# Moving weight and w_out loads behind the last v of the first batch in a fused attention and MoE kernel

## The chip, the cores and the metric

One core of a Trainium2 chip runs the whole program in one launch. The metric is the device time of that core in microseconds (us). The kernel before takes 601.93 us, the median of three runs (601.91 to 602.63).

The core has five engines that run side by side, each through its own list of instructions in order: TensorE (PE in the profile, with its weight loads as PEld), VectorE (DVE), ScalarE (ACT), GpSimd (POOL) and SyncE (SP). They wait for each other on semaphores. In this kernel SP issues every DMA transfer, one after the other, on one queue.

## The reference

Three stages follow one another (shapes: q, k, v are 4 batches x 8 heads x 576 tokens x 64; the model width is 512):

```python
# attention, per batch and head
out_d  = softmax(scale * mean4(q) @ mean4(k).T) @ mean4(v)       # pooled by 4, then repeated 4 times
out    = repeat(out_d, 4) + softmax(where(|i-j| < 4, scale * q @ k.T, -1e9)) @ v
x      = heads side by side                                      # 2304 tokens x 512
# gated feed-forward, d_ff = 1536
x      = (sigmoid(x @ w_gate) * (x @ w_val)) @ w_out
# soft mixture of experts, 8 experts x 4 slots, hidden width 1024
logits = x @ phi
slots  = softmax(logits, over tokens).T @ x
slots  = relu(slots[e] @ w1[e]) @ w2[e]  for each expert e
y      = softmax(logits, over slots) @ slots
```

## The kernel before, in words

Attention works on 16 pairs of heads, four pairs to a batch. For pair p the steps are: `Q0 Q1 K0 K1` (TensorE turns q and k, ScalarE copies them), `pool_Q pool_K pool_V` (GpSimd sums groups of four), `S0 S1` (local scores), `Sd` (pooled scores), `mx0 mx1` and `mxd` (VectorE, maxima), `ex` and `exd` (ScalarE, exponentials), `norm norm_d` (VectorE), `PT0 PT1 PT2` (TensorE turns the local probabilities; ScalarE copies PT0 and PT2, VectorE PT1), `PdT0 PdT1` (the same for the pooled ones, both copied by ScalarE), `PVd` (pooled output), `PV0 PV1 PV2` (local output; VectorE adds the pooled one and writes x into `xraw`). The tile `vloc` of the local v, `qtok`, `ktok` and `v4` exist once, so each is loaded again only when its readers are done.

The feed-forward products work on 18 tiles of 128 tokens, in three chunks of 512 columns, `gate` and `val` for each. Each product is made of three passes over split values: x and the weights are each split into a high part (`xs` on ScalarE, `w_hi` on ScalarE) and a rest (`xs` on VectorE, `w_lo` on VectorE). The weights come as twelve pieces of 512 KB: pieces 0 and 1 are gate's chunk 0, 2 and 3 are val's chunk 0, 4 to 7 are chunk 1, 8 to 11 are chunk 2. A piece that is not there blocks ScalarE at its `w_hi` (L636), and the first tile's product waits for the `w_lo` of its own pieces (L940).

w_out comes in twelve pieces of 256 KB for the step `WT` (TensorE turns one, ScalarE copies it) and `GP` (its product with phi); four stages in `xraw` hold them, so piece f + 4 is loaded when `WT` f is done (L496 to L499, L558).

`program_steps` (L57) writes one order of steps by hand, and every engine walks this same order, doing its own part of each step. The `head` is made of five turns: two that start up, one with FIRST_TURNS' last string (turn 0), HEAD_TURN for turns 1 and 2, LAST_TURN for turn 3. A step marked + belongs to the next pair (++ the one after that). In turn p (1 or 2) the order is: scores of pair p+1, `w_hi` p, the probabilities of pair p, `PVd` p, `pool_V` p+1, Q and K of pair p+2, `w_lo` p, and `PV` of pair p. The `body` begins with the list `start` (L68) and goes on with the feed-forward products, the other attention pairs strewn between them.

SP walks the order too (`sync_step`, L547): `pool_V` p makes it wait for GpSimd's pooled v and load v of pair p+1; `Q1` p and `K1` p make it load q and k of pair p+1; `PV2` p makes it load the local v of pair p+1, in six transfers. Beside these, L1147 to L1158 load weight pieces 0 to 2 after `S1` of pair 0, 3 to 5 after `PV2` of pair 0, 6 to 8 and 9 to 11 after `PV2` of pairs 1 and 2.

Of the kernel before, what the change touches and what calls it, by code (L numbers as in the profile page):

```python
# [30 lines left out]
               PV0 PV1 PV2""")  # L31
HEAD_TURN = """S0+ S1+ w_hi norm norm_d PT0 PT1 PT2 mx0+ mx1+ PdT0 PdT1 Sd+ PVd pool_V+ Q++ ex+ K++ mxd+ exd+ w_lo
               PV0 PV1 PV2"""
LAST_TURN = """S0+ S1+ w_hi norm norm_d PT0 PT1 PT2 PdT0 PdT1 w_lo PVd w_hi w_hi PV0 PV1 PV2"""

UNITS = ("Q0", "Q1", "K0", "K1", "S0", "S1", "Sd", "PdT0", "PdT1", "PVd", "PT0", "PT1", "PT2", "PV0", "PV1", "PV2",
         "WT", "GP", "GS", "TR", "LG", "LS", "ELT", "SL")
# [19 lines left out]
def program_steps(tiles, chunks, groups, batch_tokens, pairs, heads_of, w_pieces, wo_pieces):  # L57

    turns = [*zip((-2, -1, 0), FIRST_TURNS)] + [(p, HEAD_TURN) for p in range(1, heads_of - 1)] + \
            [(heads_of - 1, LAST_TURN)]
    head = attention_steps(turns, 0, heads_of + 1)
    done = set(head)
    att = [s for s in attention_steps([(p, TURN) for p in range(heads_of - 2, pairs)], heads_of, pairs) if s not in done]
    f0 = sum(s[0] == "GP" for s in head)
    split = {name: sum(s[0] == name for s in head) for name in ("w_hi", "w_lo")}
    start = [("xs", 0), ("WT", f0), ("WT", f0 + 1)]  # L68
    for n in range(split["w_lo"], 8):
        if n >= split["w_hi"]:  # L70
            start.append(("w_hi", n))
        if n < 6:
            start.append(("w_lo", n))
    start += [("mx0", heads_of), ("mx1", heads_of)]
    att = [s for s in att if s not in start]


    t0 = tiles - 3
    ff = [(name, (i, c)) for i in range(t0) for c in range(chunks) for name in ("gate", "val")]
    ff += [(name, (i, 0)) for i in range(t0, tiles) for name in ("gate", "val")]  # L80
    for c in range(1, chunks):
        ff += [("gate", (t0, c)), ("val", (t0, c)), ("gate", (t0 + 1, c)), ("gate", (t0 + 2, c)), ("val", (t0 + 1, c)),
               ("val", (t0 + 2, c))]
    place_of = {s: n for n, s in enumerate(ff)}


    after = {n: [] for n in range(len(ff) + 12)}

    def put(n, *steps):
        after[n] += steps  # L90


    marks = [(0, 3)]
    for b in range(1, pairs // heads_of):
        first_tile = b * batch_tokens // P
        k = att.index(("PV2", heads_of * (b + 1) - 1)) + 1
        marks.append((k, place_of[("gate", (first_tile, 0))] - 3))
    marks.append((len(att), marks[-1][1]))
    for (k0, n0), (k1, n1) in zip(marks, marks[1:]):
        for k in range(k0, k1):  # L100
            put(n0 + (k - k0) * (n1 - n0) // max(k1 - k0, 1), att[k])

    for n in range(6, w_pieces):
        if n >= 8:
            put(n // 2 - 4, ("w_hi", n))
        put(n // 2 - 3, ("w_lo", n))

    for f in range(f0, wo_pieces):
        n = f - f0 + 1
        if f >= f0 + 2:  # L110
            put(n - 1, ("WT", f))
        put(n, ("GP", f))
        if f % 4 == 3:
            put(n + 1, ("GS", f // 4))
    for i in range(1, tiles):

        put(place_of[("gate", (i, 0))] - 2 if i < t0 else place_of[("gate", (t0 - 1, 0))] + i - t0, ("xs", i))
    for i in range(t0):
        for c in range(chunks):
            put(place_of[("val", (i, c))] + 1, ("TR", (i, c)))  # L120
    for g, (first, size) in enumerate(groups):
        n = place_of[("val", (first + size - 1, chunks - 1))]
        if first + size < t0:
            for at, name in ((2, "LG"), (3, "LS"), (5, "ELT"), (6, "SL")):
                put(n + at, (name, g))

    last_c, g = chunks - 1, len(groups) - 3
    n = place_of[("gate", (t0, 0))]
    for at, *those in ((1, ("LG", g)), (2, ("LS", g)), (3, ("ELT", g), ("TR", (t0, 0)), ("SL", g)), (5, ("TR", (t0 + 2, 0)))):
        put(n + at, *those)  # L130
    for c in range(1, last_c):
        n = place_of[("gate", (t0, c))]
        put(n + 2, ("TR", (t0, c)))
        put(n + 5, ("TR", (t0 + 2, c)))
    n = place_of[("gate", (t0, last_c))]
    for at, *those in ((2, ("TR", (t0, last_c))), (3, ("LG", g + 1)), (4, ("LS", g + 1), *[("TR", (t0 + 1, c)) for c in range(chunks)]),
                       (5, ("ELT", g + 1), ("LG0", g + 2), ("TR", (t0 + 2, last_c)), ("SL", g + 1)),
                       (6, ("LG", g + 2)), (7, ("LS", g + 2)), (8, ("ELT", g + 2)), (9, ("SL", g + 2))):
        put(n + at, *those)
    body = []  # L140
    for n, s in enumerate(ff):
        body.append(s)
        body += after[n]
    for n in range(len(ff), len(ff) + 12):
        body += after[n]
    return head, start + body
# [36 lines left out]
def build(nc, q, k, v, w_gate, w_val, w_out, phi, w1, w2, out):  # L183
# [26 lines left out]
    FK = FF // P  # L210
# [16 lines left out]
    head, body = program_steps(TILES, FC, GROUPS, S, PAIRS, HP, len(w_pieces), FK)  # L227
# [12 lines left out]
    with ctx:  # L240
# [3 lines left out]
        def sem(name):  # L244
            return ctx.enter_context(nc.semaphore(name))
# [71 lines left out]
        WO_STAGES = KT  # L317
# [50 lines left out]
        w_hi = sem("w_hi")  # L368
        w_lo = sem("w_lo")
# [60 lines left out]
        def wait_unit(eng, s):  # L430
            eng.wait_ge(unit_ready, at[s][0] + 1)
# [57 lines left out]
        def load_pieces(sp, of):  # L489
            for i in of:  # L490
                c, m, kk = w_pieces[i]
                src = (w_gate, w_val)[m][kk * P:(kk + WK) * P, c * CW:(c + 1) * CW].rearrange("(k p) n -> p k n", p=P)
                sp.dma_start(w_views(i)[0], src).then_inc(w_in[i], 16)


        def load_wo_piece(sp, f):  # L496
            if f >= WO_STAGES:
                wait_unit(sp, ("WT", f - WO_STAGES))
            sp.dma_start(wo_stage[f % WO_STAGES], w_out[f * P:(f + 1) * P, :]).then_inc(wo_in[f % WO_STAGES], 16)  # L499
# [47 lines left out]
        def sync_step(sp, s):  # L547
            name, arg = s
            if name == "Q1" and arg + 1 < PAIRS:
                wait_unit(sp, s)  # L550
                load_pair_qk(sp, arg + 1, "q")
            elif name == "K1" and arg + 1 < PAIRS:
                wait_unit(sp, s)
                load_pair_qk(sp, arg + 1, "k")
            elif name == "PV2" and arg + 1 < PAIRS:
                wait_unit(sp, s)
                load_v_local(sp, arg + 1)
            elif name == "WT" and arg + WO_STAGES < FK:  # L558
                load_wo_piece(sp, arg + WO_STAGES)
            elif name == "pool_V" and arg + 1 < PAIRS:  # L560
                sp.wait_ge(vd_done, arg + 1)
                load_v_pooled(sp, arg + 1)
# [577 lines left out]
        @block.sync  # L1140
        def _(sp):
            load_pair_qk(sp, 0, "q")
            load_pair_qk(sp, 0, "k")
            for f in range(2):
                load_wo_piece(sp, f)
            sp.dma_start(phi_sb[:, :, :], phi.rearrange("(k p) s -> p k s", p=P)).then_inc(phi_in, 16)
            for s in head:  # L1147
                sync_step(sp, s)
                if s == ("K1", 0):
                    load_v_pooled(sp, 0)  # L1150
                    for f in range(2, WO_STAGES):
                        load_wo_piece(sp, f)
                    load_v_local(sp, 0)

                if s == ("S1", 0):
                    load_pieces(sp, range(0, 3))
                if s[0] == "PV2" and s[1] < 3:
                    load_pieces(sp, range(3 * s[1] + 3, 3 * s[1] + 6))  # L1158
            for s in body:
                sync_step(sp, s)  # L1160

            wait_free(sp, *[(f"PV{u}", PAIRS - 1) for u in range(3)])
            load_wo_tail(sp)
            for i in range(FIRST):
                wait_place(sp, place_of_tile(i))
                load_tile(sp, i)
            for i in range(FIRST, N_TILES):
                n = place_of_tile(i)
                if n < WO_SLOTS:
                    sp.wait_ge(sin_ready, 1)  # L1170
                else:
                    gone = n - WO_SLOTS
                    sp.wait_ge((w1_used, w2_used)[gone // 2 % 2], gone // 4 + 1)
                load_tile(sp, i)
            for i in range(TILES):
                sp.wait_ge((out_evac_a, out_evac_v)[i % 2], i // 2 + 1)
                sp.dma_start(out[i * P:(i + 1) * P, :], outs[:, i, :]).then_inc(out_saved, 16)
            sp.wait_ge(out_saved, 16 * TILES)
# [76 lines left out]
```

## Time and profile before

| | |
|---|---|
| Median of three runs | 601.93 us |
| The profiled execution | 604.2 us, its span from first to last instruction 602.4 us |
| TensorE, VectorE, ScalarE, GpSimd busy | 553.8, 226.7, 201.1, 100.6 us |
| Mean granted TensorE clock | 0.966 of full |
| The chain that ended last, by engine | PE 86%, DVE 5%, DMA 3%, ACT 2%, issue 1%, SP 1% |
| First gate product | 66.7 us from the span's start |

All times of rows are microseconds from the start of the span. The profiled execution is one of its kind; the table's first line is the figure that other kernels are compared with.

### The profile page before, as it was taken

What the parts mean: (1) busy time and instruction counts of PE and PEld (TensorE: products, weight loads), DVE (VectorE), ACT (ScalarE), POOL (GpSimd) and SP (SyncE); (2) the same over time, 40 slices, a digit from 0 to 9 for tenths busy, and PEclk for the clock granted to TensorE, in tenths of its full rate; (3) what the DMA queues carried; (4) which work ended last, traced back from release to release, by engine and by line L of the source; (5) the groups of instructions that cost most, each with busy time, mean ns of one, the idle gap of its engine ahead of it and who ended that gap; (6) DMA issues with size and microseconds to landing.
All of it is one profiled execution on the core that took longest, in us unless ns stands there. A gap on an engine that the chain in (4) does not pass through costs nothing.

```text
span 602.4 us, 11280 instructions
## 1 busy us (share of the span) xinstructions
PE 553.8 (92%) x4481; PEld 415.3 (69%) x4481; DVE 226.7 (38%) x506; ACT 201.1 (33%) x517; POOL 100.6 (17%) x171
## 2 busy tenths in 40 slices
PE   6486899999999999999999999999999999968983
PEld 5475677877777778877777777777787777833441
DVE  3487752424445252343326243532212221130123
ACT  4355653342532423243323334133214111130113
POOL 6655021221321211212110302110000000000000
PEclk9888898989999999999999999999999999988997
DMA  8869631212212110202021110101702256589958
GB/s 189 207 200 232 181 102 49 62 32 50 71 47 46 41 42 21 62 2 63 20 51 32 41 42 20 23 3 27 274 1 98 112 200 254 206 308 394 399 195 313
DMA packets 86707, 70.97 MB, mean 118 GB/s; under 512 B 61312, under 2 KB 65920, under 8 KB 86656
## 3 DMA queue, kind: packets, MB, share of 16 engines
q1 hardware_dynamic: 86656, 70.25, 37.7%
q8 instruction: 36, 0.59, 0.4%
q14 instruction: 15, 0.12, 0.1%
HBM read 65.52 MB, written 4.72 MB: 117 GB/s over the span
## 4 chain that ended last, share of the span: by engine, by line
PE 86%; DVE 5%; DMA 3%; ACT 2%; issue 1%; SPq 1%; DVEq 0%
PE gateb L947 26%; PE valb L947 25%; PE unitb L955 4%; PE unitb L904 3%; PE unitb L1031 3%; PE unitb L860 2%; PE gateb L1049 2%; PE unitb L895 2%; PE unitb L867 2%; PE unitb L986 2%; PE unitb L969 2%; PE unitb L875 2%; PE unitb L882 2%; DMA qtok<-in_q_dram 2%; PE unitb L910 1%
## 5 line engine op out<-in xcount | busy, mean ns | idle before, releaser
L947 PE MATMUL valb<-w_hl,xhl 128*128 128x512 f32 x648 | 164.8, 404 | 0.0
L947 PE MATMUL gateb<-w_hl,xhl 128*128 128x512 f32 x648 | 162.2, 399 | 0.0
L947 PEld LDWEIGHTS gateb<-w_hl,xhl 128*128 128x128 f32 x648 | 118.3, 188 | 32.8 <-issue 9.1
L947 PEld LDWEIGHTS valb<-w_hl,xhl 128*128 128x128 f32 x648 | 120.7, 191 | 24.5 <-issue 0.2
L666 ACT ACTIVATE hid<-gateb 128x512 f32<-128x512 f32 x54 | 32.3, 597 | 170.3 <-PE gateb L947 170.3
L786 DVE SCALAR_TENSOR_TENSOR hid<-hid,valb 128x512 f32<-128x512 f32 x54 | 37.1, 687 | 131.3 <-PE valb L947 131.3
L584 POOL TENSOR_TENSOR vd<-v 72x256 f32<-72x256 f32 x16 | 12.0, 751 | 173.1 <-PE unitb L888 167.5
L595 ACT ACTIVATE hT<-unitb 128x512 f32<-128x512 f32 x54 | 32.0, 596 | 21.5 <-PE unitb L955 21.4
L955 PE MATMUL unitb<-ident,hid 128*128 128x128 f32 x216 | 33.8, 281 | 2.5 <-DVE hid L786 1.7
L769 DVE TENSOR_TENSOR xraw<-unitb,outd 128x192 f32<-128x192 f32 x43 | 14.9, 355 | 56.0 <-PE unitb L904 55.9
L955 PEld LDWEIGHTS unitb<-ident,hid 128*128 128x128 f32 x216 | 24.7, 142 | 7.7 <-issue 4.1
L904 PE MATMUL unitb<-probT,vloc 70*64 70x64 f32 x516 | 21.8, 229 | 4.7 <-DMA vloc<-in_v_dram 4.7
L904 PEld LDWEIGHTS unitb<-probT,vloc 70*64 70x64 f32 x516 | 17.9, 139 | 11.8 <-issue 11.0
L778 DVE TENSOR_TENSOR xhl<-xraw,xhl 128x512 fp32r<-128x512 f32 x18 | 12.8, 709 | 28.6 <-ACT xhl L595 28.6
L895 PE MATMUL unitb<-ident,prob 128*70 128x128 f32 x123 | 20.5, 281 | 3.0 <-DVE prob L748 3.0
L867 PEld LDWEIGHTS unitb<-kT,qT 64*64 64x64 f32 x488 | 17.3, 139 | 5.1 <-issue 4.8
L595 ACT ACTIVATE qT<-unitb 128x384 f32<-128x384 f32 (+1 forms) x30 | 11.1, 414 | 29.2 <-PE unitb L860 29.2
L867 PE MATMUL unitb<-kT,qT 64*64 64x70 f32 x488 | 19.9, 231 | 0.2 <-ACT kT L595 0.2
L753 DVE COPY probT<-unitb 70x384 f32<-70x384 f32 x13 | 7.2, 553 | 34.5 <-PE unitb L895 34.5
L579 POOL TENSOR_TENSOR kd<-kd,kT 128x144 f32<-128x144 f32 x32 | 19.2, 600 | 2.5
L576 POOL TENSOR_TENSOR qd<-qT 128x144 f32<-128x144 f32 x16 | 9.2, 578 | 62.1 <-ACT qT L595 62.0
L579 POOL TENSOR_TENSOR qd<-qd,qT 128x144 f32<-128x144 f32 x32 | 18.8, 589 | 2.5
(178 smaller groups left out, 667.8 us busy)
## 6 DMA issues: line engine op xcount, KB each, us to landing
ew_low<-in_moe_w_dram SPq DMA_DIRECT2D x19, 1024.0 KB, 11.5
ew_high<-in_moe_w_dram SPq DMA_DIRECT2D x13, 1024.0 KB, 7.8
qtok<-in_q_dram SPq DMA_DIRECT2D x32, 144.0 KB, 2.8
ktok<-in_k_dram SPq DMA_DIRECT2D x32, 144.0 KB, 3.3
v<-in_v_dram SPq DMA_DIRECT2D x32, 144.0 KB
out_dram<-outs SPq DMA_DIRECT2D x18, 256.0 KB, 3.0
vloc<-in_v_dram SPq DMA_DIRECT2D x32, 112.0 KB
xraw<-in_moe_w_out_dram SPq DMA_DIRECT2D x12, 256.0 KB, 4.0
```

Source lines behind the costliest of these rows:

```text
L579: nc.gpsimd.tensor_tensor(dst, dst, src[j], ALU.add).then_inc(step if j == 2 else done, 1)
L595: return nc.scalar.activation(dst, src, ACT.Copy, scale=scale)
L666: nc.scalar.activation(hid[:, i % NH, c * CW:(c + 1) * CW], gateb[n % 2][:, :], ACT.Tanh, scale=0.5)\
L769: nc.vector.tensor_tensor(dst.rearrange("p (g j) -> p g j", j=POOL), ub[:, 0:3 * QT].rearrange("p (g j) -> p g j", j=POOL), up, ALU.add).t ...
L778: nc.vector.tensor_tensor(xhl[:, arg % NX, 1, :, :], xraw[:, :, tok:tok + P], xhl[:, arg % NX, 0, :, :].bitcast(F32), ALU.subtract).then_i ...
L786: nc.vector.scalar_tensor_tensor(out=here, in0=here, scalar=1.0, in1=valb[n % 2][:, :], op0=ALU.add, op1=ALU.mult).then_inc(hid_done, 1)
L867: last = mm(ub[rows, (t - t0) * KW:(t - t0 + 1) * KW], qT[rows, t * QT:(t + 1) * QT], kT[rows, key_start(t):key_start(t) + KW], start=True ...
L895: last = nc.tensor.transpose(ub[0:KW, j * P:(j + 1) * P], prob[:, arg % 2, 3 * u + j, :], ident[:])
L904: last = mm(ub[rows, j * QT:(j + 1) * QT], vloc[:, t, h, :], probT[:, t, h * QT:(h + 1) * QT], start=True, stop=True)
L947: last = mm(bank[:, :], xhl[:, i % NX, x, kk, :], w_hl[:, c, m, w, kk, :], start=j == 0, stop=j == len(order) - 1)
L955: last = nc.tensor.transpose(ub[:, j * P:(j + 1) * P], hid[:, i % NH, f * P:(f + 1) * P], ident[:])
L1031: last = mm(up_b[e % 2][j * NS:(j + 1) * NS, 0:GC], sT[:, kk, :], tile_rows(0, e, kk)[:, j * GC:(j + 1) * GC], start=kk == 0, stop=kk == K ...
```

## The change: what it does

The steps of the attention and of the products stay. What moves:

- Weight pieces 1 and 2 are issued on SP after `PV2` of pairs 0 and 1 (behind the local v of pairs 1 and 2), and only piece 0 after `S1` of pair 0. Pieces 3 to 11 are issued after `PV2` of pair 2, behind the local v of pair 3.
- w_out pieces 2 to 5 are issued between these weight pieces, after `PV2` of pair 2. Before, pieces 2 and 3 were issued ahead of the first local v, 4 and 5 at `WT` 0 and 1.
- `w_hi` 4 and 5 leave the last turn of the head for the body's start; the splits of pieces 6 to 11 stand pairwise (`w_hi`, `w_lo`) behind the first three products.
- `WT` 2 and 3 move from ahead of the first gate product to behind the first gate and the first val product.

```diff
-LAST_TURN = """S0+ S1+ w_hi norm norm_d PT0 PT1 PT2 PdT0 PdT1 w_lo PVd w_hi w_hi PV0 PV1 PV2"""
+LAST_TURN = """S0+ S1+ w_hi norm norm_d PT0 PT1 PT2 PdT0 PdT1 w_lo PVd PV0 PV1 PV2"""
...
-    split = {name: sum(s[0] == name for s in head) for name in ("w_hi", "w_lo")}
-    start = [("xs", 0), ("WT", f0), ("WT", f0 + 1)]
-    for n in range(split["w_lo"], 8):
-        if n >= split["w_hi"]:
-            start.append(("w_hi", n))
-        if n < 6:
-            start.append(("w_lo", n))
+    split = sum(s[0] == "w_lo" for s in head)
+    start = [("xs", 0)]
+    for n in range(split, 6):
+        start += [("w_hi", n), ("w_lo", n)]
...
     for n in range(6, w_pieces):
-        if n >= 8:
-            put(n // 2 - 4, ("w_hi", n))
-        put(n // 2 - 3, ("w_lo", n))
+        put(n // 2 - 3, ("w_hi", n), ("w_lo", n))
 
     for f in range(f0, wo_pieces):
         n = f - f0 + 1
-        if f >= f0 + 2:
-            put(n - 1, ("WT", f))
+        put(n - 1, ("WT", f))
         put(n, ("GP", f))
...
-            elif name == "WT" and arg + WO_STAGES < FK:
+            elif name == "WT" and 2 <= arg < FK - WO_STAGES:
                 load_wo_piece(sp, arg + WO_STAGES)
...
                 if s == ("K1", 0):
                     load_v_pooled(sp, 0)
-                    for f in range(2, WO_STAGES):
+                    load_v_local(sp, 0)
+
+                if s == ("S1", 0):
+                    load_pieces(sp, range(0, 1))
+                if s[0] == "PV2" and s[1] < 2:
+                    load_pieces(sp, range(s[1] + 1, s[1] + 2))
+                if s == ("PV2", 2):
+                    load_pieces(sp, range(3, 6))
+                    for f in range(2, 6):
                         load_wo_piece(sp, f)
-                    load_v_local(sp, 0)
-
-                if s == ("S1", 0):
-                    load_pieces(sp, range(0, 3))
-                if s[0] == "PV2" and s[1] < 3:
-                    load_pieces(sp, range(3 * s[1] + 3, 3 * s[1] + 6))
+                        if f < 5:
+                            load_pieces(sp, range(2 * f + 2, 2 * f + 4))
```

## Rows read from the trace of the kernel before

**Rows 1.** The page, 40 equal slices of the span: busy tenths of TensorE and DMA.
```profile
PE   6486899999999999999999999999999999968983
DMA  8869631212212110202021110101702256589958
```
**Rows 2.** The chain of waits in order of time: start us, us, what.
```profile
18.07 9.60 DMA qtok<-in_q_dram
...
64.81 1.90 PE unitb L910 x8
66.71 2.84 PE gateb L947 x12
...
75.94 0.59 PE unitb L910 x4
...
128.42 4.34 PE valb L947 x12
```
**Rows 3.** Timeline of TensorE: start us, us, line, what, and idle before with its releaser.
```profile
23.82 0.95 PE L875 MATMUL valb<-kd,qd 64*64 64x144 f32 x12 [2.19 <-POOL kd L579]
27.81 1.19 PE L860 MATMUL unitb<-ident,qtok 96*128 96x96 f32 x6 [3.03 <-DMA qtok<-in_q_dram]
...
37.97 0.71 PE L888 MATMUL unitb<-probdT,vd 72*64 72x144 f32 x8
...
47.53 0.71 PE L888 MATMUL unitb<-probdT,vd 72*64 72x144 f32 x8
...
58.54 0.71 PE L888 MATMUL unitb<-probdT,vd 72*64 72x144 f32 x8 [0.56 <-ACT probdT L595]
62.96 0.57 PE L904 MATMUL unitb<-probT,vloc 70*64 70x64 f32 x12 [3.71 <-DMA vloc<-in_v_dram]
```
**Rows 4.** Timeline of GpSimd, the end of pooled k and three pool_V steps.
```profile
21.95 1.73 POOL L579 TENSOR_TENSOR kd<-kd,kT 128x144 f32<-128x144 f32 x2
26.52 0.72 POOL L584 TENSOR_TENSOR vd<-v 72x256 f32<-72x256 f32 x1 [2.85 <-DMA v<-in_v_dram]
...
38.84 1.12 POOL L584 TENSOR_TENSOR vd<-v 72x256 f32<-72x256 f32 x1 [5.85 <-PE unitb L888]
...
41.71 0.72 POOL L588 TENSOR_TENSOR vd<-vd,v 72x256 f32<-72x256 f32 x1
...
59.40 0.72 POOL L584 TENSOR_TENSOR vd<-v 72x256 f32<-72x256 f32 x1 [4.41 <-PE unitb L888]
...
61.00 0.72 POOL L588 TENSOR_TENSOR vd<-vd,v 72x256 f32<-72x256 f32 x1
```
**Rows 5.** Timeline of SP's queue: start of the issues, us that they took.
```profile
16.77 0.84 SPq L482 DMA_DIRECT2D v<-in_v_dram  x2
...
20.03 5.30 SPq L464 DMA_DIRECT2D ktok<-in_k_dram  x2
28.88 0.74 SPq L482 DMA_DIRECT2D v<-in_v_dram  x2
29.66 0.92 SPq L464 DMA_DIRECT2D qtok<-in_q_dram  x2
...
33.03 0.50 SPq L469 DMA_DIRECT2D vloc<-in_v_dram  x1
...
36.35 0.39 SPq L493 DMA_DIRECT2D w_raw<-in_moe_w_val_dram  x1
```
**Rows 6.** Timeline of ScalarE: w_hi 1, and copies of PT2 and PdT1 in turn 1.
```profile
31.58 1.09 ACT L595 ACTIVATE w_hl<-w_raw 128x1024 fp32r<-128x1024 f32 x1
...
36.54 0.49 ACT L595 ACTIVATE probT<-gateb 70x384 f32<-70x384 f32 x1 [0.54 <-PE gateb L895]
...
37.22 0.40 ACT L595 ACTIVATE probdT<-unitb 72x288 f32<-72x288 f32 x1
```
**Rows 7.** The tile w_raw, three pieces issued at 49.7 to 50.6: issue to landing.
```profile
DMA to landing us min/median/max: 3.9/4.8/6.0
```
**Rows 8.** Windows of 2 us: stretch, length, granted clock, DMA share, GB/s.
```profile
26.00:28.00 2.00, 0.50 0.54 107
...
54.00:56.00 2.00, 0.50 1.08 376
```

More of the change, by code:

```diff
@@ L1150, in _ @@
                     load_v_pooled(sp, 0)
-                    for f in range(2, WO_STAGES):
-                        load_wo_piece(sp, f)
                     load_v_local(sp, 0)
                 if s == ("S1", 0):
-                    load_pieces(sp, range(0, 3))
-                if s[0] == "PV2" and s[1] < 3:
-                    load_pieces(sp, range(3 * s[1] + 3, 3 * s[1] + 6))
+                    load_pieces(sp, range(0, 1))
[4 more added lines that the diff above has]
+                    for f in range(2, 6):
+                        load_wo_piece(sp, f)
+                        if f < 5:
+                            load_pieces(sp, range(2 * f + 2, 2 * f + 4))
             for s in body:
```

## The prediction, made before the changed kernel was run

> **What bounds the kernel now.** I read the page first. Its 40 slices show TensorE full from about 70 us on, and only 4 to 8 tenths busy in the first four slices, while the DMA engines are busiest there [rows 1]. So the token part (from the first gate product at 66.71) runs at TensorE's own pace, and a microsecond won or lost before that product is a microsecond of the whole, unless the token part stalls anew. Everything therefore turns on when the first gate product starts, and on whether the moved work fits beside the products behind it.
>
> Next the chain of waits shows what the head hangs on: 9.60 us on a q transfer, then TensorE, VectorE and v transfers in turn, up to the gate product [rows 2]. TensorE's own rows say what it stood idle for: 2.19 us for GpSimd's pooled k, 3.03 us for that q, and 3.71 us for the last local v of the batch [rows 3]. SP's rows say why q was late: v of pair 1 was issued at 16.77, and the second k of pair 2 only left SP at 25.33, since that issue blocked behind a full queue (5.30 us) [rows 5]. Ahead stood six w_out pieces and three weight pieces. The first three weight pieces are the only ones that the head reads before its last turn.
>
> **What the change takes away.** Four w_out transfers (1 MB) and two weight pieces (1 MB) leave the queue before q of pair 2. At the 376 GB/s that the queue moved when it held weight pieces [rows 8] that is some 5.6 us of transfer. So q and k of pair 2 land by about 23 us, and the 3.03 us wait goes. What is late next is GpSimd: it finishes pooled k at 23.68 [rows 4], TensorE's Sd at 23.82 stays where it is [rows 3], and TensorE then runs straight on through Sd, Q, K and PV of pair 0 (0.95, then some 1.3 each), to about 27.5. v of pair 1 has landed too (GpSimd had waited for it to 26.52), so GpSimd starts pool_V of pair 1 at once: 23.7 + three additions, 2.32 as in the undisturbed case (59.40 to 61.72) [rows 4] = 26.05. SP can issue v of pair 2 at 26.1 instead of 28.88. So far a gain of 2.8 us on SP.
>
> **What it adds: a wait on ScalarE in each turn.** The program of steps has w_hi 1 in turn 1, w_hi 2 in turn 2, w_hi 3 in turn 3, each behind S0 and S1 and ahead of PT0, PT2, PdT0 and PdT1 on ScalarE. That order is not changed. But piece 1 is now issued only behind v of pair 1 (after PV2 of pair 0), piece 2 behind v of pair 2, piece 3 behind v of pair 3. Before, the piece was there long before its turn (w_hi 1 ran at 31.58 without a wait [rows 6]). Now ScalarE stands at w_hi until a piece has landed that was issued in that same turn, and behind it are queued the copies of PT0, PT2, PdT0 and PdT1; TensorE's PVd waits for these, GpSimd's pool_V for PVd, SP's next v for pool_V, and behind that v stand q, k, local v and the next piece. That closes a loop through SP:
>
> 1. PVd ends, GpSimd starts: 0.16 (38.68 to 38.84). Three additions: 2.32; the worst row gives 3.59 (38.84 to 42.43), where VectorE was at work on large tiles [rows 3, 4]. I take 2.32, since VectorE will have done those while ScalarE waited.
> 2. SP: v, q, k. From 28.88 to 33.03 it took 4.15, with an idle queue ahead; without any blocking it would be 0.74 + 0.92 + 0.92 + gaps = 2.7 [rows 5]. I take 4.05, the nearest row being the one with no weights in front.
> 3. Six issues for local v: 33.03 to 36.35 = 3.32 [rows 5].
> 4. The piece, issue to landing: 3.9 for the first of three [rows 7].
> 5. ScalarE: w_hi 0.1 + 1.09; then four copies at about 0.39 from start to start and 0.40 for the last = 1.5 [rows 6].
> 6. TensorE: PVd 0.1 + 0.71 [rows 3].
>
> Sum 0.16 + 2.32 + 0.03 + 4.05 + 3.32 + 3.9 + 1.2 + 1.5 + 0.8 = 17.3 us for a turn. The turns of before, from PVd to PVd, were 9.56 (38.68 to 48.24) and 11.01 (to 59.25) [rows 3]. Lower bound 15.9 (unblocked issues), upper 18.6 (slow additions).
>
> Step 4 is where a rule can be weighed. In this trace a piece of 512 KB lands 3.9 us after its issue at best. The Trainium skill (DMA: Bandwidth & Descriptors, Anatomy of one DMA) fits a transfer as about 2.0 us plus its bytes at 436 GB/s, which would make an estimated 3.2 us; three turns at that would come out 2.1 us shorter. The row has the same tile and the same queue, so the row decides.
>
> **The head, followed through.** v of pair 2 is issued at 26.1; steps 2 to 6 are 14.8; PVd of pair 1 ends at 40.9 (before 38.68). PVd of pair 2 ends at 58.2 (before 48.24), that of pair 3 at 75.5 (before 59.25). Local v of pair 3 has landed by then, so the 3.71 us wait is gone. To the first gate product remain PV0 at 0.1 + 0.57, and VectorE's sum and ScalarE's xs, which I put at 1.2 together (copies of such sizes take 0.4 to 0.5 [rows 6], with hand-overs): 1.9, where before it was 7.46 (wait 3.71, PV, and two w_out units 1.90 [rows 2, 3]). So the gate product starts at 77.4 instead of 66.71: +10.7. The two w_out units are not saved; they come behind the products at 0.59 each: +1.2 [rows 2]. Together +11.9.
>
> **The clock.** It stood at 0.50 in 26 to 28 us, after TensorE had idled 2.19 and 3.03 us [rows 3, 8]. In the new turns it idles some 8 us of each 17 just ahead of PVd, so the first gate product probably begins at the lower level; a product of 12 matmuls took 4.34 there against 2.84 [rows 2]. At most 1.7 more, at least 0; I take 0.7. Total **+12.6 us**.
>
> **What is hidden.** Pieces 3 to 11 and w_out 2 to 5 are issued behind local v of pair 3, at about 68.4. Piece 3 lands at 72.3, and at 376 GB/s [rows 8] each further piece takes 1.4 and each w_out piece 0.7: piece 5 at 75.1, 7 at 78.6, 9 at 82.1, 11 at 85.6. With products of 2.84, splits of 1.1 and the tanh between them, ScalarE reaches w_hi 4 at about 78, w_hi 6 at 81, w_hi 8 at 84 and w_hi 10 at 88, each behind its landing. VectorE's w_lo 7 ends some 8.5 us after the first gate product starts (own sums as above); val (0,1), which needs it, comes at 11.4. The cover is two to three microseconds thick; without it TensorE would wait by the shortfall. The splits cost TensorE nothing. q, k and v of pair 5 stand behind the weights in the queue but are read over 10 us later: nothing.
>
> **Result.** The profiled execution took 604.2 around a span of 602.4; the sum is a difference against that span, and the median of the runs, 601.93, is 2.3 below that execution. 601.9 + 12.6 = 614.5. Ends of the likeliest case: 15.9 a turn, issues unblocked in the first too (gate at 73.2) and no clock loss, 601.9 + 7.7 = 609.6; 18.6 a turn, slow clock, 601.9 + 17 = 619.
>
> **Rivals.**
> - *Faster: the emptier queue wins.* If a piece landed before ScalarE comes to its w_hi, the loop would not close, and the head would lose the 3.03 wait, some 2 us of blocked k in a later turn, and the w_out units ahead of the product: gate at about 59.6, -7.1 + 1.2 = -5.9, so **596**. For it: the DMA engines really are the head's busiest part. Against: ScalarE would come to w_hi 1 near 27.5, and SP's issues alone (steps 2 and 3) keep piece 1 from leaving before 33. It decides from the point at which a piece lands less than about 1 us after local v and SP reaches it 6 us sooner. Chance 0.07.
> - *Slower still: starved splits.* If the long queue moves at 60% of that rate, some 230 GB/s instead of 376, nine pieces and three w_out pieces (5.5 MB) take 24 us, not 14.6; w_hi 10 would wait some 6 us on ScalarE with the copies of w_out and the tanh behind it: about +17 to +19, **620**. For it: the thin cover. Against: weight rows are long and ran fast. Chance 0.08.
> - *No effect in sum.* The gain at 18 us and the loop cancel, or pieces are late only once: **602**. It needs turns of about 12 us, below every bound above. Chance 0.03.
> - The likeliest case as worked out: 0.82.
>
> A run of this kernel can tell about 0.2% (1.2 us) from no change. Faster 0.07, same 0.03, slower 0.90. The range leaves out the two smaller cases and reaches to where the starved case begins: 607.5 to 620.
>
> **What would show it.** Right: ScalarE idle 7 to 10 us before w_hi 1, 2 and 3, released by a DMA of w_raw; PVd at about 40, 57 and 75; no TensorE wait for q of pair 2; the first gate product near 77; from there the token part as before, with no wait on w_lo. Wrong: w_hi 1 to 3 start without a wait; turns of 12 us; the product near 60; or long waits for w_raw behind the first product. The number I trust least is step 2, whether k blocks on SP without weights ahead.

## The result, and the profile after

The changed kernel takes **614.5 us**, median of four runs (612.3 to 616.0), against 601.9 for the kernel before on the same chip: a ratio of 1.0226 (95% interval 1.0199 to 1.0253). It is slower by 12.6 us. Single runs of either kernel differ by 3 to 4 us; the profiled execution took 615.5 us around a span of 613.7.

The page of the changed kernel, span and the rows of slices (one slice is 15.3 us), beside those of [rows 1]. PEclk is TensorE's granted clock in tenths; that row of the kernel before stands below.

```profile
span 613.7 us, 11280 instructions
PE   5756599999999999999999999999999999978983
PEclk9866689998999999999999999999999999998998
DMA  8433893212122021111111110100700537589968
```

```profile
PEclk9888898989999999999999999999999999988997
```

Two things are to be seen. TensorE is full from the sixth slice on in both kernels, but its third and its fifth fall from 8 tenths to 5. And the DMA engines, the busiest part of the old head, are at 3 and 4 tenths in the second to fourth slice: they have little to do while everything waits. A head that looked bound by its transfers has become one that is bound by something else, and the clock row shows 6 in the third to fifth slice, where it showed 8.

What the head now waits for, from ScalarE's waits between 18 and 110 us (who waited for whom: us in total, times, longest):

```profile
ACT w_hl L589 <- DMA w_raw<-in_moe_w_val_dram: 19.4, 2, 9.9
ACT w_hl L589 <- DMA w_raw<-in_moe_w_gate_dram: 9.9, 1, 9.9
```

Three waits of almost ten microseconds, one for each of w_hi 1, 2 and 3. In the kernel before, w_hi 1 followed the instruction ahead of it without idle time [rows 6]. ScalarE's timeline has them in place (start, us, operation, idle before and releaser):

```profile
37.39 1.06 ACT L589 ACTIVATE w_hl<-w_raw 128x1024 fp32r<-128x1024 f32 x1 [9.88 <-DMA w_raw<-in_moe_w_gate_dram]
38.35 0.47 ACT L589 ACTIVATE probT<-unitb 70x384 f32<-70x384 f32 x1
...
54.49 1.06 ACT L589 ACTIVATE w_hl<-w_raw 128x1024 fp32r<-128x1024 f32 x1 [9.54 <-DMA w_raw<-in_moe_w_val_dram]
...
72.00 1.06 ACT L589 ACTIVATE w_hl<-w_raw 128x1024 fp32r<-128x1024 f32 x1 [9.89 <-DMA w_raw<-in_moe_w_val_dram]
```

TensorE's timeline shows the same turns from the other side: PVd of pairs 1, 2 and 3, each released by the last PdT copy, and the first gate product.

```profile
23.02 0.95 PE L869 MATMUL valb<-kd,qd 64*64 64x144 f32 x12 [0.92 <-POOL kd L573]
23.91 0.72 PE L854 MATMUL unitb<-ident,qtok 96*128 96x96 f32 x6
...
39.84 1.23 PE L882 MATMUL unitb<-probdT,vd 72*64 72x144 f32 x8 [7.62 <-ACT probdT L589]
...
56.99 1.23 PE L882 MATMUL unitb<-probdT,vd 72*64 72x144 f32 x8 [4.53 <-ACT probdT L589]
...
74.50 1.23 PE L882 MATMUL unitb<-probdT,vd 72*64 72x144 f32 x8 [5.79 <-ACT probdT L589]
...
77.62 5.16 PE L941 MATMUL gateb<-w_hl,xhl 128*128 128x512 f32 x12
...
93.75 0.95 PE L869 MATMUL unitb<-kd,qd 64*64 64x144 f32 x12
```

The second row is what the change was good for: q of pair 2 no longer holds TensorE (before: 3.03 us [rows 3]). The next three end at 41.07, 58.22 and 75.73, where they ended at 38.68, 48.24 and 59.25 [rows 3]. The gain of the early part is used up before the first of them.

The chain of waits, one turn of it, has the second half of the loop, from SP's issues for the local v to PVd (start, us, what):

```profile
48.07 0.61 SPq L466
...
50.48 0.32 SPq L469
50.84 3.63 DMA w_raw<-in_moe_w_val_dram
...
55.45 0.85 ACT probT L589 x2
56.30 0.30 ACT probdT L589
...
56.99 1.23 PE unitb L882 x8
```

And SP's queue in that turn (start of the issues, us that they took):

```profile
43.58 0.74 SPq L476 DMA_DIRECT2D v<-in_v_dram  x2
44.36 0.93 SPq L458 DMA_DIRECT2D qtok<-in_q_dram  x2
45.34 2.05 SPq L458 DMA_DIRECT2D ktok<-in_k_dram  x2
47.43 0.60 SPq L463 DMA_DIRECT2D vloc<-in_v_dram  x1
...
50.84 0.39 SPq L487 DMA_DIRECT2D w_raw<-in_moe_w_val_dram  x1
```

From 43.58 to 50.84 SP does nothing but issue transfers that stand ahead of the one that ScalarE needs. For the first half of the loop these rows are the evidence and not the chain, which reaches the local v by way of TensorE's next scores (to 47.62). The program makes that issue wait only for PV2 of pair 1, and this ended at 45.30; SP was issuing k until 47.39, so it is v, q and k that hold the local v back.

### The profile page after: what moved, and what is told of

Its sections match the earlier page's. It is cut to its first block, busy times and chain, and to the rows that moved or that the text cites. A ratio compares the mean times of both kernels' runs of the same rounds, so it can differ in the third digit from the quotient of the medians.

```text
span 613.7 us, 11280 instructions
## 1 busy us (share of the span) xinstructions
PE 558.3 (91%) x4481; PEld 419.6 (68%) x4481; DVE 228.6 (37%) x506; ACT 200.2 (33%) x517; POOL 99.4 (16%) x171
## 2 busy tenths in 40 slices
DMA packets 86707, 70.97 MB, mean 116 GB/s; under 512 B 61312, under 2 KB 65920, under 8 KB 86656
## 4 chain that ended last, share of the span: by engine, by line
PE 82%; DMA 6%; DVE 3%; ACT 2%; issue 2%; SPq 2%; POOL 1%; DVEq 0%; POOLq 0%; ACTq 0%
PE gateb L941 25%; PE valb L941 24%; PE unitb L949 4%; PE unitb L898 3%; DMA ew_low<-in_moe_w_dram 3%; PE unitb L861 3%; PE unitb L854 2%; PE unitb L980 2%; PE unitb L963 2%; PE unitb L889 2%; PE unitb L869 2%; PE unitb L882 2%; PE unitb L1025 1%; PE unitb L876 1%; DMA w_raw<-in_moe_w_val_dram 1%
## 5 line engine op out<-in xcount | busy, mean ns | idle before, releaser
L941 PE MATMUL gateb<-w_hl,xhl 128*128 128x512 f32 x648 | 164.1, 402 | 0.0
L941 PEld LDWEIGHTS gateb<-w_hl,xhl 128*128 128x128 f32 x648 | 119.7, 190 | 33.3 <-issue 8.9
L882 PE MATMUL unitb<-probdT,vd 72*64 72x144 f32 x128 | 12.9, 328 | 20.9 <-ACT probdT L589 17.9
L882 PEld LDWEIGHTS unitb<-probdT,vd 72*64 72x64 f32 x128 | 8.2, 151 | 24.7 <-ACT probdT L589 18.9
L898 PEld LDWEIGHTS unitb<-probT,vloc 70*64 70x64 f32 x516 | 19.5, 150 | 6.9 <-issue 6.1
L898 PE MATMUL unitb<-probT,vloc 70*64 70x64 f32 x516 | 23.4, 240 | 0.0
L589 ACT ACTIVATE w_hl<-w_raw 128x1024 fp32r<-128x1024 f32 x12 | 12.2, 1052 | 29.3 <-DMA w_raw<-in_moe_w_val_dram 19.4
L768 DVE TENSOR_TENSOR w_hl<-w_raw,w_hl 128x1024 fp32r<-128x1024 f32 x12 | 14.6, 1242 | 14.7 <-ACT w_hl L589 14.7
```

Source lines behind the costliest of these rows:

```text
L589: return nc.scalar.activation(dst, src, ACT.Copy, scale=scale)
L768: nc.vector.tensor_tensor(lo, raw, hi.bitcast(F32), ALU.subtract).then_inc(w_lo, 1)
L882: last = mm(ub[rows, 0:SD], vd[:, c, h, :], probdT[:, c, :, h * DQ:(h + 1) * DQ], start=c == 0, stop=c == 1)
L898: last = mm(ub[rows, j * QT:(j + 1) * QT], vloc[:, t, h, :], probT[:, t, h * QT:(h + 1) * QT], start=True, stop=True)
L941: last = mm(bank[:, :], xhl[:, i % NX, x, kk, :], w_hl[:, c, m, w, kk, :], start=j == 0, stop=j == len(order) - 1)
```

## The experiments

Theory A is that of the prediction: a loop through SP's issues, the landing of a piece, ScalarE's w_hi and the copies behind it. Rival B: the cost is the long queue of weights behind the last v, which comes too close to the products. Rival C: the cost is TensorE's lower clock in a stretched head. A ratio stands to the kernel before on the same chip. Where a time is compared with the changed kernel's 614.5 us, the two ran on different chips, on which the kernel before took 600.8 to 601.9 us.

### All three pieces early

```diff
                 if s == ("S1", 0):
-                    load_pieces(sp, range(0, 1))
-                if s[0] == "PV2" and s[1] < 2:
-                    load_pieces(sp, range(s[1] + 1, s[1] + 2))
+                    load_pieces(sp, range(0, 4))
                 if s == ("PV2", 2):
-                    load_pieces(sp, range(3, 6))
+                    load_pieces(sp, range(4, 6))
```

> The changed kernel with weight pieces 1, 2 and 3 issued together with piece 0 after S1 of pair 0; the rest of the change stays (pieces 4 to 11 and w_out 2 to 5 behind the local v of pair 3). Theory A, the loop through ScalarE's w_hi: w_hi 1 to 3 start without a wait, the turns fall from 17 to about 10 us (PVd of pairs 1, 2, 3 near 33, 43, 52), since nothing is left but the local v of the pair before; first gate product near 56 instead of 77.6, then a small shortfall of pieces 8 to 11 of about 2 us: 595 us, 592 to 599. Rival B, the cost is the late and long queue of weights behind the last v (the products stand without cover): that queue is still there, so 610 or more. Rival C, the clock: half level in the head whatever the loads do, gain of 3 us at most, 611.

Measured: 595.8 us (593.7 to 599.5), ratio 0.9923 (0.9899 to 0.9948). The move of three transfers takes 19 us off the changed kernel and makes it faster than the kernel before. The late queue of pieces 4 to 11 and w_out is still there, and TensorE's rows show no wait behind it:

```profile
35.63 0.71 PE L882 MATMUL unitb<-probdT,vd 72*64 72x144 f32 x8
...
45.80 0.71 PE L882 MATMUL unitb<-probdT,vd 72*64 72x144 f32 x8
...
56.24 0.71 PE L882 MATMUL unitb<-probdT,vd 72*64 72x144 f32 x8 [0.54 <-ACT probdT L589]
...
61.45 4.91 PE L941 MATMUL gateb<-w_hl,xhl 128*128 128x512 f32 x12
66.56 2.99 PE L941 MATMUL valb<-w_hl,xhl 128*128 128x512 f32 x12
```

Rival B falls with this. The turns are 10.2 and 10.4 us, as expected. The product started at 61.5 and not at 56, since the first turn was 2.6 us longer than expected and each turn a little; in the total, my allowance of 2 us for a shortage of weights that did not come offsets a part of that. What offsets the rest is not shown; the profiled execution took 598.9 us, 3.1 above the median.

### The piece ahead of the local v

```diff
             for s in head:
+                if s[0] == "PV2" and s[1] < 3:
+                    load_pieces(sp, range(s[1] + 1, s[1] + 2))
                 sync_step(sp, s)
```

(and pieces 1 to 3 taken out of their places behind the local v).

> The changed kernel with pieces 1, 2 and 3 issued just ahead of the six issues for the local v of the same turn, instead of just behind them; nothing else. A dose of theory A: the step of 3.3 us (six issues) leaves the loop and the rest of it stays, so each of three turns falls from 17.2 to about 14 us, ScalarE's waits at w_hi from 9.9 to about 6.5 us, and the time by 3 x 3.3: 604.5 us, 602.5 to 606.5. Rival B (late weights) and rival C (clock): no change, 612 to 615. A landing time that grows with the local v queued behind it would give less than 10 us of gain, 607 to 610.

Measured: 608.8 us (608.0 to 610.0), ratio 1.0137 (1.0108 to 1.0166): 5.7 us less than the changed kernel, not 10. The direction is that of theory A, the size is not. The waits at w_hi fell from 9.9 to 8.1, not to 6.5. Issue to landing of the piece, first in the changed kernel (issued at 50.8), then in this one (issued at 45.5):

```profile
DMA to landing us min/median/max: 3.6/3.6/3.6
```

```profile
DMA to landing us min/median/max: 5.3/5.3/5.3
```

In the other two turns it was 5.0 against 3.7 and 3.9. So 3.3 us of issue were worth 1.6 to 2.2 us a turn (3.3 less 1.1 to 1.7), 5 to 6 us for three.

The expectation had named a reason: the local v queued behind the piece. The DMA packets of that turn bear it out. The piece has 256 packets of 2 KB; those of k and of the local v are below 512 B. In this version, from the piece's first packet to its last (46.91 to 49.61), and from there to its landing (50.8):

```profile
DMA packets 948, 0.69 MB, mean 255 GB/s; under 512 B 693, under 2 KB 693, under 8 KB 948
```

```profile
DMA packets 628, 0.15 MB, mean 129 GB/s; under 512 B 628, under 2 KB 628, under 8 KB 628
```

In the changed kernel, from the piece's first packet to its last (51.89 to 54.10), and it landed 0.4 us later:

```profile
DMA packets 271, 0.52 MB, mean 236 GB/s; under 512 B 16, under 2 KB 16, under 8 KB 271
```

The first packet came 1.4 us after the issue instead of 1.1, which is the price of k ahead. The piece's own packets took 2.7 us instead of 2.2, with small ones among them, and 1.2 us instead of 0.4 went by from the last one to the landing, while the engines moved small packets only. That is 0.3 us for what was ahead and 1.3 us for the local v behind.

### The waiter moved, not the load

```diff
-HEAD_TURN = """S0+ S1+ w_hi norm norm_d ... mxd+ exd+ w_lo
-               PV0 PV1 PV2"""
+HEAD_TURN = """S0+ S1+ norm norm_d ... mxd+ exd+
+               PV0 PV1 PV2 w_hi w_lo"""
```

(and w_hi 3, w_lo 3 from the last turn to the body's start).

> The changed kernel with all its transfers where it has them, but w_hi and w_lo of turns 1 and 2 stand behind PV2 of their turn instead of ahead of PT0 (and ahead of PV0), and w_hi 3, w_lo 3 in the body behind the first xs. The waiter is moved, not the load. Theory A: the copies of PT and PdT no longer stand behind the piece, the loop is open; pieces 1 and 2 land close to where w_hi now stands, so VectorE's w_lo holds the next norm back by 2 to 3 us in two turns: 599 us, 595 to 602, gate product near 61. Rival B and C: 612 or more, as the transfers are the same.

Measured: 600.4 us (598.4 to 602.3), ratio 0.9991 (0.9968 to 1.0014). Every transfer is where the changed kernel has it, and 14 us are gone: it is not where the pieces are loaded, but who stands in line behind the wait for them. The remaining delay is where it was expected, on VectorE: in turn 1 w_lo waits for w_hi, and the next norm follows. Turn 2 has the same (1.76 us), and TensorE waits 4.45 and 3.77 us for the two norms.

```profile
37.97 1.24 DVE L768 TENSOR_TENSOR w_hl<-w_raw,w_hl 128x1024 fp32r<-128x1024 f32 x1 [1.89 <-ACT w_hl L589]
39.14 0.80 DVE L736 TENSOR_REDUCE sm<-prob 128x9 f32<-128x630 f32 x1
```

### One turn of three opened

```diff
                 if s == ("S1", 0):
-                    load_pieces(sp, range(0, 1))
-                if s[0] == "PV2" and s[1] < 2:
-                    load_pieces(sp, range(s[1] + 1, s[1] + 2))
+                    load_pieces(sp, range(0, 2))
+                if s == ("PV2", 1):
+                    load_pieces(sp, range(2, 3))
```

> The changed kernel with piece 1 alone moved, to where piece 0 is issued (after S1 of pair 0); pieces 2 and 3 and everything else as in the changed kernel. A dose of theory A by count: one of the three turns is open, two are closed. PVd of pair 1 ends near 33 instead of 41, those of pairs 2 and 3 follow 17.2 us apart (50, 67), ScalarE waits nothing at w_hi 1 and 9 to 10 us at w_hi 2 and 3, the first gate product comes near 69.5: 8 us less than the changed kernel, 606.3 us, 604.5 to 608. If the turns shared one delay rather than each adding its own (the last piece alone deciding): 612 to 614.

Measured: 607.8 us (607.2 to 609.0), ratio 1.0109 (1.0081 to 1.0138). One opened turn is worth 6.7 us, about a third of the 18.7 that all three are worth in the version with pieces 0 to 3 together. So the turns add their delays one by one. The open turn takes 10.7 us from PVd to PVd (18.5 in the changed kernel), and the next two last 18.8 and 17.3 us. ScalarE does not wait at w_hi 1, and 11.6 and 9.6 us at the other two:

```profile
32.00 0.71 PE L882 MATMUL unitb<-probdT,vd 72*64 72x144 f32 x8
...
50.30 1.23 PE L882 MATMUL unitb<-probdT,vd 72*64 72x144 f32 x8 [8.28 <-ACT probdT L589]
67.58 1.23 PE L882 MATMUL unitb<-probdT,vd 72*64 72x144 f32 x8 [5.57 <-ACT probdT L589]
70.71 5.27 PE L941 MATMUL gateb<-w_hl,xhl 128*128 128x512 f32 x12
```

### The order of steps alone

The kernel before with the changed lists of steps (w_hi 4 and 5 out of the last turn, splits in pairs, WT 2 and 3 behind the first products), its transfers untouched.

> The kernel before with the changed order of steps alone (w_hi 4 and 5 out of the last turn, splits in pairs, WT 2 and 3 behind the first products); every transfer where it was before. Theory A: the order costs nothing, since the splits are hidden and WT only moves: first gate product near 65, the two WT cost 0.6 each instead of 0.95: 601.2 us, 600 to 603. If instead the moved splits starve the first products, PE would wait at val (0,1) or later, and the time would be 604 or more.

Measured: 602.05 us (599.2 to 604.4), ratio 1.0024 (1.0002 to 1.0046). That is 1.4 us, with an interval that almost reaches nothing. There is no wait on w_lo at the products, so starved splits are not what costs; whether the order costs that microsecond stays open.

Its profile shows one thing that matters for the clock. The first gate product took 5.13 us, as long as in the changed kernel (5.16), although no turn is stretched here. In windows of the kernel before and of this version (length, TensorE busy, granted clock, DMA share, GB/s):

```profile
63.50:66.50 3.00, 3.00 (x34) 0.50 1.00 382
```

```profile
60.50:66.50 6.00, 6.00 (x46) 0.50 0.91 307
```

In the kernel before, PV of pair 3 and the two w_out units filled the stretch at the lower clock behind the wait for the local v, and the product came after it (3.19 us). With `WT` 2 and 3 moved away, the product itself stands in that stretch. All nine profiled executions with the changed order and no useless work ahead of the product have it at 4.6 to 5.5 us. No run puts the two units back by themselves, so that they are the reason is argued from these windows.

### The w_out pieces late, the weights as before

```diff
                     load_v_pooled(sp, 0)
-                    for f in range(2, WO_STAGES):
-                        load_wo_piece(sp, f)
                     load_v_local(sp, 0)
...
                     load_pieces(sp, range(3 * s[1] + 3, 3 * s[1] + 6))
+                if s == ("PV2", 2):
+                    for f in range(2, 6):
+                        load_wo_piece(sp, f)
```

On top of the order alone; as in the change, `WT` 0 and 1 no longer load pieces 4 and 5.

> The kernel with only the order of steps changed (602.05 us) and now also w_out pieces 2 to 5 issued behind the last v, the weight pieces where the kernel before has them (three to a turn). This is the useful part of the change by itself: 1 MB less ahead of q of pair 2, so the wait of 3.0 us for it shrinks by the 2.7 us of that transfer: 599.4 us, 598 to 601. If the queue's length ahead of q does not matter: 602. If SP's blocked k in turn 3 takes the gain back: 601.

Measured: 598.2 us (597.0 to 600.0), ratio 0.9946 (0.9926 to 0.9967). This is the useful half of the change by itself: 3.9 us between the two medians for moving 1 MB out of the way of q of pair 2. The wait for it was 2.26 us in the version with the order alone and is gone here. The ratios (1.0024 and 0.9946) were taken on two chips, and the forecast of 2.7 us was too small for the difference; where the rest comes from is not shown.

### Useless work to hold the clock

36 matmuls of the identity ahead of PVd's wait in turns 1 to 3, into the bank that PVd overwrites:

```diff
+                if name == "PVd" and 1 <= arg < HP:
+                    wait_free(pe, reuse=s)
+                    for _ in range(36):
+                        mm(ub[:, 0:P], ident[:], ident[:], start=True, stop=True)
                 wait_free(pe, *needs(name, arg), reuse=s)
```

> The changed kernel with 36 extra 128x128 matmuls of the identity, into the bank that PVd is to write, ahead of PVd's wait in turns 1, 2 and 3: TensorE does useless work for some 5 us where it would stand idle behind ScalarE; all else the same. Theory A with the clock as its second term: TensorE's clock stays at the higher level, PVd falls from 1.23 to 0.71 in three turns (1.5 us), PV of pair 3 from 2.0 to 1.3, the first gate product from 5.16 to 2.9: 4 us and more of gain, 610.3 us, 609 to 612; the waits at w_hi stay at 9.9. If the clock does not matter to the chain: 614.5. If the filler outlasts the wait: above 614.5.

Measured: 611.4 us (610.4 to 611.9), ratio 1.0161 (1.0138 to 1.0184): 3.1 us less than the changed kernel. The waits at w_hi are no shorter (10.9 and 19.9 us in sum, against 9.9 and 19.4). Between 28 and 84 us TensorE's mean granted clock is 1.00, in the changed kernel 0.63, and its rows show it:

```profile
57.52 0.71 PE L886 MATMUL unitb<-probdT,vd 72*64 72x144 f32 x8 [0.16 <-issue]
...
73.67 0.71 PE L886 MATMUL unitb<-probdT,vd 72*64 72x144 f32 x8 [0.20 <-issue]
...
76.03 2.98 PE L945 MATMUL gateb<-w_hl,xhl 128*128 128x512 f32 x12 [0.59 <-ACT xhl L589]
```

So the clock is a second term of some 3 us, and rival C is no more than that: the other 10 us stay. Not all of the 3 us belong to the stretched turns, since the version with the order alone has the slow first product too. The filler's 8.3 us in each turn reached to within 0.5 us of PVd, so it may have taken a little of its gain back.

### Each piece one turn earlier, and the best version

```diff
                 if s == ("S1", 0):
-                    load_pieces(sp, range(0, 1))
+                    load_pieces(sp, range(0, 2))
                 if s[0] == "PV2" and s[1] < 2:
-                    load_pieces(sp, range(s[1] + 1, s[1] + 2))
+                    load_pieces(sp, range(s[1] + 2, s[1] + 3))
                 if s == ("PV2", 2):
-                    load_pieces(sp, range(3, 6))
+                    load_pieces(sp, range(4, 6))
```

> The changed kernel with each of pieces 1, 2 and 3 issued one turn earlier: 0 and 1 after S1 of pair 0, 2 behind the local v of pair 1, 3 behind the local v of pair 2; the rest of the change stays. Theory A: each piece then lands some 4 us or more before its w_hi, so the loop is open at the price of only one piece (1.3 us of transfer) ahead of q of pair 2, where the version with pieces 0 to 3 together had three: 593.5 us, 591 to 596, about 2 us under that version's 595.8. Rival B (late weights are the cost): as the changed kernel, 612 or more. If the piece one turn earlier still came late in turns 2 and 3: 598 to 604.

Measured: 595.2 us (592.5 to 598.1), ratio 0.9900 (0.9870 to 0.9929); a second time, on another chip:

> The version with pieces 1, 2 and 3 issued one turn earlier, once more, as the neighbour of the next one on the same chip: 595.2 us as before, 594 to 596.5.

594.3 us (592.6 to 595.9), ratio 0.9887 (0.9854 to 0.9919). This beats both kernels, the one before by 1.0 to 1.1%. PVd of pair 1 starts at 32.16 in its profile, against 35.63 with pieces 0 to 3 together. There TensorE waited 0.74 us for q of pair 2 and then ran at a granted clock of 0.50 (25 to 34 us), where this version has no such wait and 1.00; but in the median the two versions differ by no more than their runs scatter.

Two attempts to add the clock's 2 us to it gained nothing. With 6 extra matmuls in each of three turns and 12 ahead of the last local v:

> The version with pieces one turn earlier, and with extra matmuls of the identity: 6 ahead of PVd in turns 1 to 3, and 12 ahead of the wait for the local v of pair 3. They are to hold the clock up to the first gate product, which ran 4.91 us for 12 matmuls in the version with pieces 0 to 3 together instead of 2.9. 2 us under the version without them: 591.5 us, 590 to 594. If the waits are short already, the filler costs what it takes (6 x 0.15 three times) and gains nothing: 594 to 595.

595.0 us (593.8 to 598.4), ratio 0.9905 (0.9875 to 0.9935). In its profile the filler outlasts the waits; the 6 matmuls took 1.6 us in each turn, where the expectation had 0.9. With 8 ahead of that v alone:

> The version with pieces one turn earlier, with 8 extra matmuls of the identity (about 2 us of useless work at the higher clock) ahead of the wait for the local v of pair 3 and nowhere else. In the version without them that wait is 2.07 us and the first gate product then runs at the lower clock, 5.00 us for 12 matmuls. Theory, the clock as second term: product at 3.0 us if the clock holds, 1 to 2 us less in the time: 593.7 us, 592.5 to 595. If the clock has fallen before the filler starts (TensorE also idles just ahead of it), nothing is gained: 595.2, or 595.7 where the filler outlasts the wait.

595.6 us (593.1 to 598.3), ratio 0.9903 (0.9869 to 0.9936). Here the profile shows what was meant, and still no gain:

```profile
52.55 2.05 PE L896 MATMUL unitb<-ident 128*128 128x128 f32 x16
...
56.36 3.02 PE L944 MATMUL gateb<-w_hl,xhl 128*128 128x512 f32 x12 [0.56 <-ACT xhl L589]
...
62.81 0.43 PE L914 MATMUL unitb<-hid,phi_sb 128*32 128x128 f32 x8 [0.23 <-ACT hid L589]
```

The product takes 3.0 us instead of the 4.64 of the version without filler in the same batch, and behind it TensorE now waits for ScalarE, which splits weights there: twice 0.23 us. At Sd of pair 4 this version is still 1.9 us ahead (70.97 against 72.84). The rest goes at 92.6 to 96.0 us, where TensorE's granted clock is 0.50 in this version and 1.00 in the other. The same val product, with the filler and without:

```profile
93.49 4.17 PE L944 MATMUL valb<-w_hl,xhl 128*128 128x512 f32 x12
```

```profile
94.63 3.00 PE L941 MATMUL valb<-w_hl,xhl 128*128 128x512 f32 x12
```

The next rows start at 97.49 and 97.47, and the spans are 591.3 and 591.4 us. In this pair of executions, then, the slow stretch was moved and not removed. Whether that holds for the medians is not shown; what sets the place of such a stretch stays open.

## Why the prediction was right, point by point

**The early gain.** Forecast: no wait for q of pair 2, SP issues v of pair 2 at 26.1. Measured: no wait, 26.64. The wait is right; the time owes something to two errors that offset each other. GpSimd began its additions at 22.83, 0.9 us before the forecast, and they took 3.78 us instead of 2.32.

**Step 1, GpSimd.** Forecast 2.32 for three additions, since VectorE would be quiet: 2.32 in turns 1 and 2 (41.23 to 43.55). Right, and the rows agree with the reason: VectorE is idle there, and in the first turn, where it was busy, they took the 3.78 (22.83 to 26.61).

**Step 2, v, q and k on SP.** The number I trusted least: forecast 4.05 (the row that it was taken from gives 4.15, 28.88 to 33.03), measured 3.85 (43.58 to 47.43) and 4.08; 3.54 in the first.

**Steps 3 to 6.** Six issues 3.41 for 3.32. The landing 3.7, 3.6 and 3.9 for 3.9; the piece issued at 12.4 us, with less ahead of it, took 3.5. The Trainium skill's estimate of 3.2 (DMA: Bandwidth & Descriptors, Anatomy of one DMA) was too low for every one of them; that section gives the fit for transfers issued from GpSimd, and these are issued from SP, so it was no yardstick for this queue. ScalarE's part, from the start of w_hi to the end of the last copy, was 2.4 for 2.7. PVd was 1.23 for 0.71, at the lower clock, the one link that was much longer; in turn 2 the shorter links of SP and ScalarE took that back.

**The sum.** A turn of 17.3 was forecast; 17.15 and 17.51 were measured. First gate product: forecast 77.4, measured 77.6. The mechanism and its size are right.

**The clock, mis-sized.** I took 0.7 us for it, at most 1.7. In the chain of waits, from which that sum was made, the first product took 5.13 us against 2.84 before: +2.3, beyond my upper end (TensorE's timeline has 5.16 against 3.19, +2.0). The reason that I gave, idle time in the new turns, is at most a part: with the order alone the product is as slow. In windows of 2 us (length, TensorE busy, granted clock, DMA share, GB/s) the level is 0.50, the lower of the clock's two (1.2 and 2.4 GHz), up to 82 us:

```profile
76.00:78.00 2.00, 2.00 (x33) 0.50 1.05 388
...
80.00:82.00 2.00, 2.00 (x6) 0.50 1.04 385
82.00:84.00 2.00, 2.00 (x12) 0.93 1.06 391
```

By the chain, the product starts 10.9 us later (77.65 for 66.71) and lasts 2.3 longer, and the two w_out units behind it take 0.44 and 0.59: 14.3 in sum, and 14.1 is measured at Sd of pair 4 (93.75, before 79.64). The span is longer by 11.3 only. What came back was clock too: the kernel before had low stretches later on, which the changed kernel did not have in the same places:

```profile
101.97 4.12 PE L947 MATMUL valb<-w_hl,xhl 128*128 128x512 f32 x12
...
548.11 3.59 PE L1031 MATMUL unitb<-ew_low,sT 128*32 128x256 f32 x32 [0.37 <-ACT sT L595]
```

These two took 3.00 and 1.93 in the changed kernel. So the exact agreement of 614.5 owes something to luck: a term too small by 1.6 us met stretches elsewhere that gave back 2.8. Such stretches fall differently from run to run, and single runs scatter with them: of the version with pieces one turn earlier, the run of 592.6 us had a mean granted clock of 0.987 and that of 595.9 us 0.971.

**A reading of the page.** The prediction calls the first four slices the ones where the DMA engines are busiest; [rows 1] has them as busy in the last four. No term of the sum hangs on it.

**What was hidden.** The split of pieces 6 to 11 beside the products cost no wait on w_lo, and the queue behind the last v moved at 385 to 391 GB/s, no slower than the 376 that the sum used. The rival of starved splits did not occur, neither here nor in the version with pieces 0 to 3 together, whose products start 16 us earlier (ScalarE waited 2.4 us in sum for pieces there, TensorE for none).

**The rivals.** The emptier queue did not win, for the reason given: ScalarE was ready for w_hi 1 at 27.5 and SP could not issue piece 1 before 33.66. Its time of 596 us is, however, just what the versions with earlier pieces reach.

## What to carry to other kernels

A late load need not cost by its bytes; here it cost through what stood in order behind the first instruction that waited for it. Before moving a transfer, find that instruction, list what its engine has queued behind it, and follow whether one of those in turn releases the next transfer: then the wait repeats every turn. Full DMA engines say that transfers are in each other's way, not which of them can be moved; here w_out could, and weight pieces 1 to 3 had to come one turn earlier than the change put them.

## What the runs showed of the hardware that I had not expected

A transfer issued 3.3 us earlier on the same queue landed only 1.6 to 2.2 us earlier (issue to landing 5.0 to 5.3 us instead of 3.6 to 3.9). In the turn looked at, 0.3 us of the loss came from k ahead of it and 1.3 us from the local v issued behind it, whose small packets ran among its own and kept the engines busy until it landed.

In these profiles TensorE's slow stretch hit what stood behind the last wait of the head. With 8.3 us of useless matmuls in each gap the first product took 2.98 us, without them 5.16; and with two w_out units ahead of it, as in the kernel before, 3.19, against 5.13 with the order of steps alone changed. Filling the gap was no sure gain: in the one pair of executions compared, the product that gained 1.6 us was followed by one that lost 1.2 us, 37 us later.
